# Odd weight chunks split wholly on GpSimd, weight steps and V sums moved, layer one unrolled

### What does this kernel compute?

```python
def _attn_ref(q, k, v):                      # (4, 8, 576, 64)
    q_d, k_d, v_d = (means of 4 neighbouring positions)      # 144 positions
    out_d = sm_attn(q_d, k_d, v_d)           # softmax attention over the pooled positions
    out_up = np.repeat(out_d, factor, axis=2)
    mask = np.abs(pos[:, None] - pos[None, :]) < factor
    scores = np.where(mask, scale * np.matmul(q, k.transpose(0, 1, 3, 2)), -1000000000.0)
    attn = softmax(scores)
    return out_up + np.matmul(attn, v)

x = attn_out.transpose(0, 2, 1, 3).reshape(B * S, H * D)      # 2304 tokens x 512
h = x @ moe_w_in                             # 512 x 2048, layer one
x = (h * (1.0 / (1.0 + np.exp(-h)))) @ moe_w_out
h = x @ moe2_w_in                            # layer two
out = np.where(h > 0.0, h, np.exp(np.minimum(h, 0.0)) - 1.0) @ moe2_w_out
```

### Which lines change?

- GpSimd splits the odd chunks alone, with three operations (scale, copy to f16, subtract); ACT no longer takes part in them.
- The V sums of the attention come behind the normalisation in each slot, in the first segment at slots 1, 2, 5 and 6; the loads of q and k of both first pairs are issued ahead of the V loads.
- In the first segment the maxima of weight 0 are taken at later slots; its top, spread and scale, and the splits of its chunks 0 to 3, come behind the segment.
- The maxima, tops, spreads and splits of weights 1 to 3 get other places; spreads are three places or more behind the top.
- In later segments the scores are issued behind the values of the same slot.
- The last tile of layer one spreads the maximum of x behind 16 instead of 4 groups of its first output part.
- All eight tiles of layer one are unrolled on every engine; the warm-up matmuls stay as they were.

```diff
@@ -451,7 +449,7 @@
         BOTH = (0, 1)
 
         def slot_pe(pe, base, k, n, halves=BOTH, first=False, hf=0):
-            if 0 in halves and k < n:
+            if 0 in halves and first and k < n:
                 pe_scores(pe, base, k, first, hf)
             if first:
                 pe_keep_warm(pe, WARM_SLOT)
@@ -459,6 +457,8 @@
                 pe_values(pe, base, k - V_LAG, first, hf)
             if first:
                 pe_keep_warm(pe, WARM_SLOT)
+            if 0 in halves and not first and k < n:
+                pe_scores(pe, base, k, first, hf)
             if 1 in halves and 0 <= k - T_LAG < n:
                 pe_turn(pe, base, k - T_LAG, first)
 
@@ -481,10 +481,12 @@
                 act_exp(act, base, k, first)
 
         def slot_pool(pool, base, k, n, halves=BOTH, first=False, hf=0):
-            if 0 in halves and k < PAIRS and hf == 0:
-                pool_v(pool, base, k // 2, k % 2, first)
             if 0 in halves and 0 <= k - 1 < n:
                 pool_norm(pool, base, k - 1, first)
+            if first and k in V_SLOT:
+                pool_v(pool, base, V_SLOT.index(k) // 2, V_SLOT.index(k) % 2, first)
+            if 0 in halves and not first and k < PAIRS and hf == 0:
+                pool_v(pool, base, k // 2, k % 2, first)
 
 
         def chunk(ap, c):
@@ -577,15 +579,11 @@
             wait_split(act, i, c)
             act.wait_ge(w_scale_steps, 3 * i + 3)
             scale = w_scl[:, i, WSCALE:WSCALE + 1]
-            if c % 2 == 0:
-                act.activation(slot_chunk(half_words(i, 0, c)), raw_split(i, c), ACT.Copy,
-                               scale=scale).then_inc(w_hi[0], 1)
-                return
-            act.activation(slot_chunk(half_words(i, 0, c)), raw_split(i, c), ACT.Copy, scale=scale)
-            act.activation(raw_split(i, c), raw_split(i, c), ACT.Copy, scale=scale).then_inc(w_hi[1], 1)
+            act.activation(slot_chunk(half_words(i, 0, c)), raw_split(i, c), ACT.Copy,
+                           scale=scale).then_inc(w_hi, 1)
 
         def dve_weight_lo(dve, i, c):
-            dve.wait_ge(w_hi[0], lo_count(i, c))
+            dve.wait_ge(w_hi, lo_count(i, c))
             dve.scalar_tensor_tensor(out=slot_chunk(half_words(i, 1, c)), in0=raw_split(i, c),
                                      scalar=w_scl[:, i, WSCALE:WSCALE + 1], in1=slot_chunk(half_words(i, 0, c)),
                                      op0=ALU.mult, op1=ALU.subtract).then_inc(w_lo[0], 1)
@@ -599,62 +597,61 @@
             pe.wait_ge(w_max_done, i + 1)
             pe_spread(pe, W_SPREAD_BANK[i], w_max[:, i, WCH:WCH + 1]).then_inc(w_spread, 1)
 
-        def pool_weight_lo(pool, i, c):
-            pool.wait_ge(w_hi[1], lo_count(i, c))
-            pool.tensor_tensor(slot_chunk(half_words(i, 1, c)), raw_split(i, c), slot_chunk(half_words(i, 0, c)),
-                               ALU.subtract).then_inc(w_lo[1], 1)
+        def pool_weight_split(pool, i, c):
+            wait_split(pool, i, c)
+            pool.wait_ge(w_scale_steps, 3 * i + 3)
+            raw, hi = raw_split(i, c), slot_chunk(half_words(i, 0, c))
+            done = 2 * (lo_count(i, c) - 1)
+            pool.tensor_scalar(raw, raw, w_scl[:, i, WSCALE:WSCALE + 1], None, ALU.mult).then_inc(w_pool_steps, 1)
+            pool.wait_ge(w_pool_steps, done + 1)
+            pool.tensor_copy(hi, raw).then_inc(w_pool_steps, 1)
+            pool.wait_ge(w_pool_steps, done + 2)
+            pool.tensor_tensor(slot_chunk(half_words(i, 1, c)), raw, hi, ALU.subtract).then_inc(w_lo[1], 1)
 
         def wait_weight(pe, i, c):
             pe.wait_ge(w_lo[c % 2], lo_count(i, c))
 
 
-        FIRST = 2
-        SEEN1_AT, TOP1_AT, SCALE1_AT, SPLIT1_AT = 1, 8, 9, 10
-        SEEN2_AT, TOP2_AT, SCALE2_AT, SPLIT2_AT = 2, 12, 13, 4
-        SEEN3_AT, TOP3_AT, SPREAD3_AT, SCALE3_AT = 15, 25, 2, 3
+        SEEN1_AT, TOP1_AT, SPREAD1_AT = [0, 2, 4, 6], 8, 11
+        SEEN2_AT, TOP2_AT, SPREAD2_AT = [2, 5, 8, 11], 12, 15
+        SEEN3_AT, TOP3_AT, SPREAD3_AT = [15, 18, 21, 24], 26, 2
+        SPLIT0_AT, SPLIT1_AT, SPLIT2_AT = [-1, -1, 2, 5], [12, 14, 17, 20], [4, 10, 16, 22]
 
         def seen_at(t, place):
 
-            if t == 0 and 0 <= place - SEEN1_AT < WCH and (place - SEEN1_AT) % 2 == 0:
-                return 1, (place - SEEN1_AT) // 2
-            if t == 1 and 0 <= place - SEEN2_AT < 3 * HALF_CH and (place - SEEN2_AT) % 3 == 0:
-                return 2, (place - SEEN2_AT) // 3
-            if t == 1 and 0 <= place - SEEN3_AT < 3 * HALF_CH and (place - SEEN3_AT) % 3 == 0:
-                return 3, (place - SEEN3_AT) // 3
-            return None
-
-        def splits_at(t, place):
-
-            if t == 0 and place % 2 == 0 and FIRST <= place // 2 + FIRST < WCH:
-                yield 0, place // 2 + FIRST
-            if t == 0 and 0 <= place - SPLIT1_AT < WCH:
-                yield 1, place - SPLIT1_AT
-            if t == 2 and 0 <= place - SPLIT2_AT < 3 * WCH and (place - SPLIT2_AT) % 3 == 0:
-                yield 2, (place - SPLIT2_AT) // 3
+            for tile, i, places in ((0, 1, SEEN1_AT), (1, 2, SEEN2_AT), (1, 3, SEEN3_AT)):
+                if t == tile and place in places:
+                    yield i, 2 * places.index(place)
+
+        def split_at(t, place):
+
+            for tile, i, places in ((0, 0, SPLIT0_AT), (0, 1, SPLIT1_AT), (2, 2, SPLIT2_AT)):
+                for n in range(HALF_CH):
+                    if t == tile and place == places[n]:
+                        yield i, 2 * n
+
+        TOP_AT = {(0, TOP1_AT): 1, (1, TOP2_AT): 2, (1, TOP3_AT): 3}
+        SPREAD_AT = {(0, SPREAD1_AT): 1, (1, SPREAD2_AT): 2, (2, SPREAD3_AT): 3}
 
         def dve_weights_at(dve, t, place):
-            if seen_at(t, place):
-                i, n = seen_at(t, place)
-                dve_weight_max(dve, i, 2 * n)
-            if (t, place) in ((0, TOP1_AT), (1, TOP2_AT), (1, TOP3_AT)):
-                dve_weight_top(dve, {TOP1_AT: 1, TOP2_AT: 2, TOP3_AT: 3}[place])
-            if (t, place) in ((0, SCALE1_AT), (1, SCALE2_AT), (2, SCALE3_AT)):
-                dve_weight_scale(dve, {SCALE1_AT: 1, SCALE2_AT: 2, SCALE3_AT: 3}[place])
-            for i, c in splits_at(t, place):
-                if c % 2 == 0:
-                    dve_weight_lo(dve, i, c)
+            for i, c in seen_at(t, place):
+                dve_weight_max(dve, i, c)
+            if (t, place) in TOP_AT:
+                dve_weight_top(dve, TOP_AT[t, place])
+            if (t, place) in SPREAD_AT:
+                dve_weight_scale(dve, SPREAD_AT[t, place])
+            for i, c in split_at(t, place):
+                dve_weight_lo(dve, i, c)
 
         def act_weights_at(act, t, place):
-            if seen_at(t, place):
-                i, n = seen_at(t, place)
-                act_weight_sum(act, i, 2 * n + 1)
-            for i, c in splits_at(t, place):
+            for i, c in seen_at(t, place):
+                act_weight_sum(act, i, c + 1)
+            for i, c in split_at(t, place):
                 act_weight_hi(act, i, c)
 
         def pool_weights_at(pool, t, place):
-            for i, c in splits_at(t, place):
-                if c % 2:
-                    pool_weight_lo(pool, i, c)
+            for i, c in split_at(t, place):
+                pool_weight_split(pool, i, c + 1)
 
 
         def x_col(row):
@@ -667,12 +664,14 @@
 
         XS_PIECES = [slice(0, 1), slice(1, KC)]
 
-        def dve_split(dve, layer, n, t, bank=h_bank1[0]):
+        def dve_split(dve, layer, n, t, bank=h_bank1[0], first=False):
 
             T, xs = (TILE1, xs1) if layer == 0 else (TILE2, xs2)
             src = x_all[:, :, bass.ds(T * t, T)]
             dve.tensor_reduce(x_col(XMAX), src, AX.XY, ALU.max,
                               apply_absolute_value=True).then_inc(x_max, 1)
+            if first:
+                dve_weight_scale(dve, 0)
             dve.wait_ge(x_spread, n + 1)
             dve.tensor_reduce(x_col(XALL), psum[:, bank, 0:P], AX.X, ALU.max).then_inc(x_all_max, 1)
             dve.wait_ge(x_all_max, n + 1)
@@ -779,7 +778,7 @@
                 if f % 4 == 3:
                     for k, half in slots_in(hf is not None, FC + 4 * d + f // 4):
                         slot_pe(pe, 2 * t + 2, k, SEG, half, hf=hf)
-                    if spread is not None and f // 4 == 0:
+                    if spread is not None and f // 4 == (3 if hf is None else 0):
                         pe_x_spread(pe, spread)
 
         def dve_out1(dve, t, d):
@@ -839,11 +838,9 @@
 
         SLOTS = SEG + V_LAG
 
-        MAX_SLOT = {0: 3, 2: 5, 4: 6, 6: 8}
-        SUM_SLOT = {1: 4, 3: 5, 5: 7, 7: 8}
-        SCALE_SLOT = 9
-        HI_SLOT, LO_SLOT = [10, 11], [11, 12]
-
+        V_SLOT = [1, 2, 5, 6]
+        MAX_SLOT = {0: 5, 2: 7, 4: 9, 6: 11}
+        SUM_SLOT = {1: 6, 3: 8, 5: 10, 7: 11}
         PLACE0 = 1
 
         def slots_in(attention, place):
...
@@ -886,44 +892,44 @@
             def load_split(i, c):
```

(105 more changed lines are left out.)

### What did one profiled run look like?

The page is one execution under the profiler, slowest core; times in us unless marked ns, Lnnn a source line. Parts: engine busy times, 40 slices in busy tenths (PEclk is TensorE's granted clock), DMA queues, the critical chain, the costliest instruction groups (busy, mean ns, idle before and its releaser), DMA issues.

```text
span 956.4 us, 18490 instructions
## 1 busy us (share of the span) xinstructions
PE 906.2 (95%) x6689; PEld 596.5 (62%) x6689; DVE 538.1 (56%) x1252; ACT 441.2 (46%) x1235; POOL 137.1 (14%) x155
## 2 busy tenths in 40 slices
PE   4986898999999999899999999999999999999998
PEld 3654575676777777677777766546455465554553
DVE  4676847658668376484674565517437266173450
ACT  2657816628736255174261554417135063270440
POOL 5222422102333101231011030000000000000000
PEclk8588799999999999999999999999999999999999
DMA  9710354441321101210000040000000000000000
GB/s 253 262 40 1 94 164 138 151 142 46 95 76 42 38 4 49 78 39 27 14 1 2 1 176 1 3 32 1 12 23 0 22 11 11 22 0 22 12 1 33
DMA packets 26537, 51.14 MB, mean 53 GB/s; under 512 B 1952, under 2 KB 9312, under 8 KB 26464
## 3 DMA queue, kind: packets, MB, share of 16 engines
q1 hardware_dynamic: 26464, 50.16, 16.5%
HBM read 45.43 MB, written 4.72 MB: 52 GB/s over the span
## 4 chain that ended last, share of the span: by engine, by line
PE 83%; ACT 6%; DVE 4%; issue 4%; DMA 3%; SPq 1%; ACTq 0%; DVEq 0%
PE psum L723 33%; PE psum L824 19%; PE psum L774 19%; PE psum L301 3%; PE psum L255 2%; ACT prob L354 2%; DMA region<-in_w_in 2%; PE psum L275 1%; PE psum L443 1%; PE psum L248 1%; PE psum L293 1%; DVE g_words L760 1%; DMA x_all<-in_w_in 1%; ACT g_words L740 1%; DVE gs L750 1%
## 5 line engine op out<-in xcount | busy, mean ns | idle before, releaser
L723 PE MATMUL psum<-xs_words,region 128*128 128x288 f16 (+1 forms) x2688 | 398.9, 307 | 12.6 <-DVE gs L750 11.1
L723 PEld LDWEIGHTS psum<-xs_words,region 128*128 128x128 f16 x2688 | 260.3, 99 | 132.8 <-DVE gs L750 11.6
L774 PE MATMUL psum<-g_words,region 128*128 128x288 f16 x1536 | 204.4, 288 | 0.0
L824 PE MATMUL psum<-region,g_words 128*128 128x512 f16 x864 | 188.3, 379 | 0.0
L774 PEld LDWEIGHTS psum<-g_words,region 128*128 128x128 f16 x1536 | 146.6, 98 | 39.3
L824 PEld LDWEIGHTS psum<-region,g_words 128*128 128x128 f16 x864 | 84.6, 98 | 100.2
L805 DVE TENSOR_SCALAR region<-region 128x384 f32<-128x384 f32 x96 | 34.6, 360 | 129.9 <-ACT region L796 129.9
L382 POOL TENSOR_TENSOR prob<-prob,stat 96x408 f32<-96x408 f32 (+1 forms) x80 | 63.2, 791 | 305.0 <-DVE stat L375 305.0
L733 ACT ACTIVATE act<-psum,x_scl 128x288 f32<-128x288 f32 x64 | 31.9, 499 | 143.0 <-PE psum L723 142.9
L796 ACT ACTIVATE region<-psum,x_scl 128x384 f32<-128x384 f32 x96 | 55.7, 580 | 74.0 <-PE psum L723 74.0
L833 ACT ACTIVATE region<-psum,x_scl 128x512 f32<-128x512 f32 x18 | 12.4, 687 | 165.7 <-PE psum L824 165.7
(11 more groups left out here) (86 smaller groups left out, 819.0 us busy)
## 6 DMA issues: line engine op xcount, KB each, us to landing
x_all<-in_w_out SPq DMA_DIRECT2D x16, 512.0 KB, 4.8
x_all<-in_w_in SPq DMA_DIRECT2D x16, 512.0 KB, 7.7
region<-in_w_out SPq DMA_DIRECT2D x10, 512.0 KB, 7.5
region<-in_v_win SPq DMA_DIRECT2D x16, 306.0 KB
region<-in_k_t SPq DMA_DIRECT2D x8, 582.0 KB, 7.2
region<-in_q_t SPq DMA_DIRECT2D x16, 288.0 KB, 4.6
out<-region SPq DMA_DIRECT2D x18, 256.0 KB, 2.0
region<-in_w_in SPq DMA_DIRECT2D x8, 512.0 KB, 16.0
```

What stands on the lines that cost most here:

```text
L723: mm = pe.matmul(dst, w[:, a, f // FG, c, P * (f % FG):P * (f % FG) + P], xs[:, b, c, :], start=(c == 0 and (a, b) == (0, 0)), stop=(c == ...
L774: mm = pe.matmul(dst, w_out1_parts[:, a, d, f, :], g1[:, b, f, :], start=(f == 0 and (a, b) == (0, 0)), stop=(f == FC - 1 and (a, b) == PA ...
L824: mm = pe.matmul(dst, g2[:, b, f, P * o:P * o + P], w_out2_parts[:, a, f, :], start=(f == 0 and (a, b) == (0, 0)), stop=(f == FC - 1 and ( ...
```

### How fast was the old version?

| what | before |
|---|---|
| median time of three runs | 958.96 us |
| the profiled execution, its own time | 958.23 us |
| its span | 956.4 us |
| PE busy | 906.2 us (95%) |
| DVE, ACT, GpSimd busy | 538.1, 441.2, 137.1 us |
| mean granted TensorE clock | 0.964 |
| span 0 to 48 us: PE busy | 34.5 us |
| span 48 to 120 us: PE busy; clock in its three thirds | 54.9 us; 0.83, 0.86, 0.79 |
| span 160 to 200 us: PE busy, clock | 35.23 us, 0.91 |
| PE waits for the maximum of x (L596 <- DVE L674) | 3.5 us in 2 waits, the longest 2.2 |
| all DMA | 51.14 MB |

### Did it help?

The kernel needs nearly the same time, 0.27% less.

The changed kernel takes 954.19 us (median of 20 runs, 950.67 to 956.8); the kernel before takes 956.63 us in 20 runs. The ratio is 0.9973 (95% interval 0.9963 to 0.9983): 2.4 us faster, where 23 were forecast.

The account below looks back on a forecast made before the run. The prediction took PE to bound the kernel, busy 906.2 of 956.4 us, with its idle time and slow clock to be won; 6 + 7 + 4 + 4 + 2 = 23 us gave 936 us, range 918 to 951.

Parts of the forecast that it names:

- hold nothing: First segment: V sums held a normalisation, PE stood 5.9 us; behind the normalisation they hold nothing, worth about 5 us.
- A later spread: Tile 0's hidden part: the later spread gives back most of a 6.0 us wait, within the 7 us taken there.
- First segment, 6 us: First segment: about 5 us from V sums, 3 from scale and first splits leaving the slots, 2 lost behind; net 6.
- Tile 0's hidden part, 7 us: First hidden chunk to first output, 52.4 us: 7 us back from the later spread and ACT's shorter gate waits.
- ACT's relief: Tile 0: ACT, free of two operations of 1.1 us for each odd chunk, shortens gate waits; part of the 7 us.
- Tile 1, 4 us faster: Tile 1: PE idles 4.8 us between 160 and 200 us at clock 0.91; 4 us come back.
- Looped tiles, 4 us from unrolling: Looped tiles: PE idles 4.0 us in one stretch with a loop turn; unrolling gives 4 us over both turns.
- Last tile, 2 us: Last tile: the later spread gives 2 us.
- The danger named, GpSimd's added passes holding DVE: Layer one's twelve chunks: 24 holds of 1.3 us, 31 us on the gate path, 967 us; most expected hidden; slower 0.06.

### Why was the prediction wrong?

The forecast was 936 us, 23 us faster, in a range of 918 to 951; the kernel came out at 954.2, 2.4 us faster. The gains came out near their forecast sizes, though in part for other reasons. The losses of the moved steps were not in the sum at all.

In what follows a tile's hidden part is its 16 hidden chunks, at places 0 to 15, and its outputs are the matmuls behind them. The gate is DVE's step on a hidden chunk (L749) that PE waits for. A spread is the small matmul that brings a weight's maximum to all partitions (L594).

**The main cause.** Two moved steps in tile 1 gave back 9.6 us, over half of the 18.2 us between forecast and result. With the V sums (the sums that pool V for the attention, on GpSimd) alone put back ahead of the normalisations in the later segments, the changed kernel took 949.2 instead of 954.2 us. With the spread and scale of weight 2 at place 13 instead of 15 besides, it took 944.5, inside the range. The rest of the miss is mostly tile 2 and tile 0's outputs, whose losses the sum didn't have either.

- *V sums behind normalisations.* The step that failed: the forecast said that behind the normalisation the V sums "hold nothing". That is true of PE and false of the load queue: the next V load waits for the sum, and the next weight chunks are issued behind it. One slot later for the sum put the chunk loads 5.4 us later in tile 1, and PE's wait for the gate went from 3.3 to 7.4 us. In the first segment the same order was right: the wait of 5.9 us for a normalisation went.
- *A later spread.* The forecast took it as removing PE's waits for a maximum (6.0 us in tile 0, 1.3 in tile 1), and those did go. But PE also waits, ahead of a tile's outputs, until DVE has read the spread. At place 15, the last of the hidden part, DVE came to that step only after an attention slot and a weight maximum, and PE stood 3.1 us. The forecast had no term for this wait.

Term by term, forecast against the profiled executions:

- *First segment, 6 us: measured 4.1.* The last attention output began 6.6 us earlier (41.2 instead of 47.8 us), where 8 were forecast for the slots. From its end to the first hidden matmul the stretch grew from 8.2 to 10.8 us, where 2 were forecast, since DVE now makes the scale and two low words there while GpSimd splits beside it. The two low words took 5.2 us together, against 1.3 each when alone. The profiled execution with the V sums put back in the later segments alone, whose first segment is the same code, gained 7.1 us here, so the term's size is not settled.
- *Tile 0's hidden part, 7 us: measured 7.4.* The size is right, the reasons only in part. The wait of 6.0 us for the maximum went. ACT's relief was to shorten the waits for the gate, and those in this part were 7.6 us against 5.9 before; with the old division of the odd chunks at the new places the part took 44.1 us, no more than the 45.0 of the change. PE's clock rose from 0.84 to 1.00 in this part, but that didn't set its length either: the kernel with the V sums put back, whose code in tile 0 is the same, had 0.88 and took 45.7 us, and DVE was busy for 40.6 to 41.6 us in both.
- *Tile 1, 4 us faster: measured 5.6 slower.* With both steps moved back as above it is 67.4 us against 70.3 before, so 2.9 us of the forecast gain were there and hidden under 8.5 us of new losses.
- *Looped tiles, 4 us from unrolling: measured 4.5, with a wrong reason for part of it.* The forecast counted two turns; the loop has two rounds and one turn between them. Unrolling alone shortened these four tiles by 2.9 us and the kernel before by 2.6. The rest is the order of scores and values: with the scores put ahead again these tiles gave back 1.6 us, and PE waited 5.5 us more in all for exponentials. The forecast had no term for it.
- *Last tile, 2 us: measured 2.5, by luck.* The wait of 2.2 us for the maximum of x went, but one of 1.5 us for another DVE step (L773 <- DVE x_all L786) came. The other 1.8 us are PE's busy time in these outputs, 23.9 us at a clock of 1.00 instead of 25.7 at 0.94. The kernel before with unrolling alone had 24.0 us and 1.00 there, with its wait of 2.2 us still in place.
- *The danger named, GpSimd's added passes holding DVE: real, and still a gain on balance.* For each DVE operation that overlaps a pass of GpSimd's splits, take its time beyond the shortest of its kind. These holds sum to about 35 us, against 15 before; 20 us more, where the forecast named 31 at worst. How much of it reached PE was not measured apart. With the old division of the work the changed kernel was 6.3 us slower. An example of a hold that did reach PE, in tile 2 of the changed kernel:

```profile
248.26 2.84 POOL L605 TENSOR_SCALAR x_all<-x_all,w_scl 128x1024 f32<-128x1024 f32 x1
...
251.16 1.47 POOL L607 CAST region<-x_all 128x1024 f16<-128x1024 f32 x1
252.72 2.12 POOL L609 TENSOR_TENSOR region<-x_all,region 128x1024 f16<-128x1024 f32 x1
```

```profile
252.75 2.10 DVE L373 TENSOR_SCALAR stat<-stat 96x4 f32<-96x4 f32 x1
```

```profile
255.35 0.47 PE L293 MATMUL psum<-prob_t,region 72*64 72x72 f32 x8 [2.17 <-DVE d_up L404]
```

The three views are GpSimd, DVE and PE of the same 7 us. GpSimd's subtraction starts at 252.72, a DVE operation of 4 elements a partition that takes 0.15 us elsewhere lasts until the subtraction ends, and PE stands 2.2 us for the output read behind it. The Trainium skill ("SBUF — State Buffer", section "SBUF: two separate sides") says that GpSimd and some DVE operations share a pair of ports that one of them holds for its whole instruction; the ends of these two (254.84 and 254.85) agree with that.

**What stays open.** Tile 2 is 5.2 us longer than before. Of this, 1.6 us went with a lower clock in this execution: PE was busy 30.8 us in its outputs at 0.95, and 29.2 us at 1.00 in two others of the same code. GpSimd's odd splits three places later brought its hidden part back to 35.4 us (35.6 before, 37.1 changed); that gave 2.2 us of the whole kernel (946.96 instead of 949.19 us). About 2 us more in its outputs are left, where PE stood 2.2 us in the hold above. Tile 0's outputs are 3.3 us longer. PE waits 4.9 us there instead of 2.1, most of it for an attention output on DVE (2.7) and for normalisations on GpSimd (1.7). Neither the old division of the chunks (33.8 us) nor the old order of scores (33.7) brought the 31.4 of before back. That splits of weight 1 were moved from places 10 to 17 to places 12 to 20, into the outputs, may be the reason; it was not tried.

### What carries over to other kernels?

An operation that leaves the critical path can still release a buffer: before moving it later, follow its semaphore through the load queue, where every load behind the waiting one is late too. A step that two engines share (here a spread and its read) has two costs, that of the asker standing for the maximum and that of PE standing for the reader; put it late enough for the first and with at least a place or two left for the second. When a change bundles moves, price each move at the stretch where it now stands, and not only at the wait that it takes away. A part of a single execution can differ by two or three microseconds from the same code in another one, so look at a second execution before giving a small difference a cause.

### What did the runs show of the hardware?

- GpSimd's passes over the same 128x1024 f32 chunk cost very differently. Scaling in place by a value per partition took 2.84 us, the copy to f16 1.04 us, and the subtraction of two inputs 2.12 us, each at its least disturbed:

```profile
L605 POOL TENSOR_SCALAR x_all<-x_all,w_scl 128x1024 f32<-128x1024 f32 x8 | 22.7, 2840 | 0.3 <-DVE w_scl L569 0.3
...
L609 POOL TENSOR_TENSOR region<-x_all,region 128x1024 f16<-128x1024 f32 x8 | 18.2, 2274 | 0.7
...
L607 POOL CAST region<-x_all 128x1024 f16<-128x1024 f32 x8 | 10.2, 1273 | 0.5
```

  The columns are busy us, mean ns of one, and idle time before. The Trainium skill ("GPSIMD Engine Reference", section 4.1, "Engine selection") calls elementwise operations with one input roughly line-rate. The copy, 1.0 ns for each of the 1024 elements of a partition, may be that. The scaling is not: with 2.8 ns it took longer than the subtraction of two inputs (2.1 ns).
- The one turn of the hardware loop, between tiles 4 and 5, cost PE about 2.7 us (outputs of tile 4 took 30.8 us instead of 29.1 unrolled, the hidden part of tile 5 33.9 instead of 32.9).
- A wait can cost more than its length, where the clock falls behind it. In the kernel with only the V sums put back ahead, the 8 us behind the wait of 3.1 us for the scale ran at a granted clock of 0.79, that is partly at the lower of the two levels (1.2 and 2.4 GHz), and tile 1's outputs took 30.8 us. With the spread at place 13 as well, the same stretch had 1.00 and the outputs took 29.1. The windows view of the first and of the second of these kernels:

```profile
172.00:180.00 8.00, 7.68 (x61) 5.69 (x62) 2.69 (x12) 1.85 (x9) 0.12 (x1) 0.79 0.41 137
```

```profile
171.00:179.00 8.00, 8.00 (x87) 6.25 (x85) 6.03 (x14) 5.00 (x22) 1.52 (x2) 1.00 0.58 173
```

  The kernel with GpSimd's odd splits of tile 2 later, which has the wait of 3.1 us too, had 0.79 in the same 8 us (172 to 180) and the same 30.8 us. In the profiled execution of the whole change the clock did not fall there (outputs 29.1 us): it had fallen before, to 0.79 from 164 to 172 us, behind the wait of 7.4 us. So the same wait does not always bring the fall.
